# Turning x to channel-major with VectorE's 32x32 block transposes instead of TensorE's

## The chip, the cores and the metric

The kernel runs on one core of a Trainium2 chip. The core has TensorE (matmuls, which write to PSUM), VectorE, ScalarE and GpSimd for work on whole tiles, SyncE (SP), which only issues transfers here, and 16 DMA engines. The time is device microseconds for one execution. Before the change it is 2441.2 us, the median of three runs (2441.2 to 2442.16).

## The reference

x has the shape (4, 4096, 192) in fp32, so 16384 tokens of 192 channels. First a causal convolution over the tokens with 7 taps, whose weights are a softmax and are shared by the 24 channels of each of 8 heads; then two feed-forward layers, each 192 to 2048 to 192:

```
w = exp(weight - max(weight)) / (sum + 1e-9)            # (8 heads, 7 taps)
out[b, s, h, g] = sum over k of w[h, k] * x_pad[b, s + k, h, g]    # six zeros ahead of each sequence
h = out @ moe_w_in;   y = (h - tanh(h)) @ moe_w_out
h = y @ moe2_w_in;    result = (relu(h) * relu(h)) @ moe2_w_out
```

## The kernel before

The tokens are worked in 32 tiles of 512. Channels lie on partitions for the convolution and for the first product of each layer, so each tile of x, which has tokens in rows in memory, has to be turned. The 192 channels make two parts: part 0 has channels 0 to 127, part 1 has channels 128 to 191 twice, on partitions 0 to 63 and 64 to 127 (the second copy carries the low halves later).

All products are made in an fp32 split into a high and a low half (`a_hi` and `a_lo`, `g_hi` and `g_lo`, and the same for the weights), with three products for one. The weights are loaded in four quarters a layer, 896 KB a quarter, and split at the start by GpSimd; the first two quarters' rounding is ScalarE's (`first_weights`).

Order of the work. Every engine has its own list of instructions, written out by hand, and they meet by semaphores. A tile takes 8 steps in layer 1 and 8 in layer 2; a step covers 256 hidden columns. A round `t` has 16 steps `k`: layer 1 of tile t (k = 0 to 7) and layer 2 of it (k = 8 to 15). TensorE runs ahead by two steps: in step k it makes the products into the hidden columns of step k (`into_hidden`) and then those out of the hidden columns of step k - 2 (`out_of_hidden_1`, `out_of_hidden_2`). Between these, for each step, ScalarE makes the tanh or relu (`nonlinear`, L449), VectorE makes g (`make_g`, L608 or L610), ScalarE rounds it (`round_g`, L443 or L462), and VectorE makes the low half (`low_g`, L617). Rounds 2 to 30 are a loop on each engine; rounds 0, 1 and 31 are written out.

The preparation of tile t + 1 is spread over round t:

- SP issues the load of a tile in two DMAs (`x_main`, L181: channels 0 to 127; `x_rest`, L182: channels 128 to 191), tokens on partitions, once the tile before has been turned; then the store of a finished tile.
- In step 4 TensorE turns the tile with an identity matrix (`turn_x`): four transposes of 128x128 for part 0 (L347) and two for part 1 (L350), into `px`, the last two of the four PSUM banks of `py`.
- In step 5 ScalarE copies the turned tile into `x_turn` behind six tokens of halo from the tile before, starts `conv` with the last tap (`copy_x_main`, `copy_x_rest`; L474, L490), and saves the tail.
- In steps 6, 7, 8, 10, 11 and 12 VectorE adds two taps each (`conv_steps`, L647); in steps 13 and 14 ScalarE and VectorE split the result into `a_hi`, `a_lo` and `a_rest`.

At the start tiles 0 and 1 go through this one after the other, without a round around them, while the weights are still being loaded and split. There the turn of tile 0 comes first on TensorE, then that of tile 1; the first convolution step of tile 1 stands ahead of the first `make_g` on VectorE, and the others lie in steps 2 to 6 of tile 0.

Of the kernel before, what the change touches and what calls it, by code (L numbers as in the profile page):

```python
# [51 lines left out]
DMA = 16  # L52


def conv_ffn_ffn(nc, x, weight, w_in_1, w_out_1, w_in_2, w_out_2, out):
# [27 lines left out]
    with ExitStack() as ctx:  # L83
# [15 lines left out]
        ident = sb("ident", [P, P])  # L99
# [8 lines left out]
        x_main = sb("x_main", [P, chunks, P])  # L108
        x_rest = sb("x_rest", [P, chunks, REST])
# [23 lines left out]
        px = py[:, 2:4]  # L133
# [8 lines left out]
        ident_ready = sem("ident_ready")  # L142
# [27 lines left out]
        N_COPIED, N_CONV = 9, 2 * (taps - 1)  # L170
# [5 lines left out]
        def _(sp):  # L176
            def load_x(t):
                if not (isinstance(t, int) and t == 0):
                    sp.wait_ge(x_turned, t)
                rows = x_rows[bass.ds(t * TILE, TILE), :].rearrange("(c p) d -> p c d", p=P)  # L180
                sp.dma_start(x_main[:], rows[:, :, 0:P]).then_inc(x_loaded, DMA)  # L181
                sp.dma_start(x_rest[:], rows[:, :, P:channels]).then_inc(x_loaded, DMA)  # L182

# [37 lines left out]
        def _(pool):  # L221

            nc.gpsimd.memset(ident[:], 0.0).then_inc(ident_ready, 1)
            nc.gpsimd.memset(head_of[:], 1.0).then_inc(head_of_ready, 1)
            pool.wait_ge(ident_ready, 1)
            nc.gpsimd.affine_select(out=ident[:], in_=ident[:], compare_op=ALU.not_equal, fill=1.0, base=0,
                                    pattern=[[-1, P]], channel_multiplier=1).then_inc(ident_ready, 1)
# [41 lines left out]
        def _(pe):  # L269
# [71 lines left out]
            def turn_x(t):  # L341


                pe.wait_ge(x_loaded, (t + 1) * (2 * DMA))
                for c in range(chunks):
                    cols = slice(c * P, (c + 1) * P)
                    nc.tensor.transpose(px[:, 0, cols], x_main[:, c, :], ident[:])  # L347
                for c in range(0, chunks, 2):
                    pair = x_rest[:, c:c + 2, :].rearrange("p c d -> p (c d)")
                    mm = nc.tensor.transpose(px[:, 1, (c // 2) * P:(c // 2 + 1) * P], pair, ident[:])  # L350
                mm.then_inc(x_turned, 1)

            def round_of(t, base):
# [3 lines left out]
                has_next = not (peeled and t == last)  # L357
                for k in range(2, 2 * steps + 2):
# [50 lines left out]

            pe.wait_ge(ident_ready, 2)  # L410
            turn_x(0)
            pe.wait_ge(x_copied, N_COPIED)
            turn_x(1)
# [27 lines left out]
        def _(sc):  # L441
# [22 lines left out]
            def copy_x_main(t):  # L464


                slot = t % per_seq
                sc.wait_ge(x_turned, t + 1)
                if not (isinstance(t, int) and t == 0):
                    sc.wait_ge(tail_saved, t)  # L470
                    sc.wait_ge(in_split, 2 * t - 1)
                copy(x_turn[:, 0, 0:halo], tails[:, 0, bass.ds(slot * halo, halo)], x_copied)
                copy(x_turn[:, 0, halo:halo + TILE], px[:, 0], x_copied)
                nc.scalar.activation(conv[:, 0], px[:, 0], ACT.Copy, scale=taps_of[:, 0, halo:taps]).then_inc(x_copied, 1)  # L474

            def copy_x_rest(t):


                slot = t % per_seq
                if not (isinstance(t, int) and t == 0):  # L480
                    sc.wait_ge(in_split, 2 * t)
                copy(x_turn[:, 1, 0:halo], tails[:, 1, bass.ds(slot * halo, halo)], x_copied)
                for half in range(2):
                    rows = x_turn[REST * half:REST * (half + 1), 1, halo:halo + TILE]
                    rows = rows.rearrange("p (a b t) -> p a b t", b=2, t=P)
                    for odd in range(2):
                        src = px[REST * odd:REST * (odd + 1), 1, 0:TILE // 2].rearrange("p (a t) -> p a t", t=P)
                        copy(rows[:, :, odd, :], src, x_copied)
                sc.wait_ge(x_copied, N_COPIED * (t + 1) - 1)
                nc.scalar.activation(conv[:, 1], x_turn[:, 1, halo:halo + TILE], ACT.Copy,  # L490
                                     scale=taps_of[:, 1, halo:taps]).then_inc(x_copied, 1)
# [80 lines left out]
            copy_x_main(0)  # L572

            first_weights(0)
            copy_x_rest(0)
# [26 lines left out]
        def _(ve):  # L602
# [34 lines left out]
            def conv_steps(t, some):  # L637


                for i in some:  # L640
                    first = isinstance(t, int) and t == 0
                    part, tap = divmod(i, taps - 1) if first else (i % 2, i // 2)
                    if tap == 0:
                        ve.wait_ge(x_copied, N_COPIED * t + (N_COPIED if part else 3))
                    else:
# [3 lines left out]
                        in1=conv[:, part], op0=ALU.mult, op1=ALU.add).then_inc(conv_step, 1)  # L649

# [15 lines left out]
            def round_of(t, base):  # L666
                peeled = isinstance(t, int)
                for k in range(2 * steps):
# [20 lines left out]
                    if k == 9:  # L689
# [16 lines left out]
                                    ALU.mult).then_inc(taps_step, 1)  # L706
            conv_steps(0, range(N_CONV // 2 + 1))
# [3 lines left out]
            conv_steps(1, range(1))  # L711
            for j in range(steps):
# [3 lines left out]
                if 2 <= j < 7:  # L716
                    conv_steps(1, range(2 * j - 2 - (j == 2), 2 * j))
# [33 lines left out]
```

## Time and profile before

| | |
|---|---|
| Time, median of 3 runs | 2441.2 us |
| Profiled execution, span | 2438.6 us |
| TensorE busy | 2408.1 us |
| VectorE busy | 1649.7 us |
| ScalarE busy | 1326.1 us |
| GpSimd busy | 68.1 us |
| DMA packets, bytes | 57377, 32.75 MB |
| Loads of a tile of x | 256 KB and 128 KB |
| Loads of a quarter of the weights | 256 KB, 2 x 128 KB, 384 KB |

The span is that of one profiled execution, from its first to its last instruction; the time of a run has the launch around it, 2.6 us more here. Busy times say what share an engine works, not what it delays: TensorE's instructions overlap, so each one's duration is longer than the step from one start to the next, and the spacing of starts is what counts. Idle time of an engine costs only where another waits for it.

### The profile page before, as it was taken

What the parts mean: (1) busy time and instruction counts of PE and PEld (TensorE: products, weight loads), DVE (VectorE), ACT (ScalarE), POOL (GpSimd) and SP (SyncE); (2) the same over time, 40 slices, a digit from 0 to 9 for tenths busy, and PEclk for the clock granted to TensorE, in tenths of its full rate; (3) what the DMA queues carried; (4) which work ended last, traced back from release to release, by engine and by line L of the source; (5) the groups of instructions that cost most, each with busy time, mean ns of one, the idle gap of its engine ahead of it and who ended that gap; (6) DMA issues with size and microseconds to landing.
All of it is one profiled execution on the core that took longest, in us unless ns stands there. A gap on an engine that the chain in (4) does not pass through costs nothing.

```text
span 2438.6 us, 31544 instructions
## 1 busy us (share of the span) xinstructions
PE 2408.1 (99%) x11972; PEld 2054.2 (84%) x11972; DVE 1649.7 (68%) x1638; ACT 1326.1 (54%) x1640; POOL 68.1 (3%) x57
## 2 busy tenths in 40 slices
PE   6999999999999999999999999999999999999999
PEld 4788888888888888888888888888888888888888
DVE  8767666667666676666667666766667666666655
ACT  4555555555555555555555555555555555555554
POOL 8200000000000000000000000000000000000000
PEclk9999999999999999999999999999999999999999
DMA  4000000000000000000000000000000000000000
GB/s 126 21 13 1 13 13 13 13 13 0 13 13 13 13 0 13 13 13 13 0 13 13 13 13 13 0 13 13 13 13 0 13 13 13 13 7 11 1 7 14
DMA packets 57377, 32.75 MB, mean 13 GB/s; under 512 B 18448, under 2 KB 55312, under 8 KB 57360
## 3 DMA queue, kind: packets, MB, share of 16 engines
q1 hardware_dynamic: 57360, 32.51, 4.6%
q8 instruction: 12, 0.20, 0.0%
q14 instruction: 5, 0.04, 0.0%
HBM read 19.92 MB, written 12.58 MB: 13 GB/s over the span
## 4 chain that ended last, share of the span: by engine, by line
PE 97%; DVE 2%; ACT 0%; issue 0%; DMA 0%; SPq 0%; DVEq 0%; ACTq 0%
PE py L335 16%; PE ph L275 10%; PE ph L284 10%; PE ph L276 10%; PE ph L277 10%; PE ph L285 10%; PE py L337 7%; PE py L318 5%; PE py L315 5%; PE py L316 5%; PE py L317 5%; PE py L314 5%; DVE conv L647 1%; PE py L347 1%; DVE g_lo L617 1%; PE py L350 0%
## 5 line engine op out<-in xcount | busy, mean ns | idle before, releaser
L617 DVE TENSOR_TENSOR g_lo<-g,g_hi 128x1024 fp32r<-128x1024 f32 x512 | 633.5, 1237 | 368.1 <-ACT g_hi L443 239.0
L449 ACT ACTIVATE act<-ph 128x1024 f32<-128x1024 f32 x512 | 525.7, 1027 | 505.9 <-PE ph L285 505.1
L335 PE MATMUL py<-wout,g_hi 128*128 128x384 f32 x2048 | 597.8, 357 | 0.3 <-DVE g_lo L617 0.3
L337 PE MATMUL py<-wout,g_lo 128*128 128x192 f32 x2048 | 512.5, 250 | 0.0
L610 DVE SCALAR_TENSOR_TENSOR g<-ph,act 128x1024 f32<-128x1024 f32 x256 | 313.6, 1225 | 217.0 <-ACT act L449 217.0
L462 ACT ACTIVATE g_hi<-act 128x1024 fp32r<-128x1024 f32 x256 | 272.3, 1064 | 285.8 <-PE py L337 201.2
L608 DVE TENSOR_TENSOR g<-ph,act 128x1024 f32<-128x1024 f32 x256 | 313.3, 1224 | 168.3 <-ACT act L449 168.3
L275 PE MATMUL ph<-a_hi,win 128*128 128x512 f32 x1024 | 413.4, 404 | 6.1 <-DVE a_lo L623 5.4
L284 PE MATMUL ph<-a_rest,win 128*128 128x512 f32 x1024 | 409.2, 400 | 4.1 <-DVE a_rest L630 4.1
L276 PE MATMUL ph<-a_hi,win 128*128 128x512 f32 x1024 | 407.7, 398 | 0.0
L277 PE MATMUL ph<-a_lo,win 128*128 128x512 f32 x1024 | 406.4, 397 | 0.0
L443 ACT ACTIVATE g_hi<-g 128x1024 fp32r<-128x1024 f32 x256 | 271.2, 1059 | 248.4 <-PE py L318 169.6
L285 PE MATMUL ph<-a_rest,win 128*128 128x512 f32 x1024 | 403.6, 394 | 0.0
L337 PEld LDWEIGHTS py<-wout,g_lo 128*128 128x128 f32 x2048 | 390.6, 191 | 10.7
L335 PEld LDWEIGHTS py<-wout,g_hi 128*128 128x128 f32 x2048 | 385.6, 188 | 12.6 <-DVE g_lo L617 0.5
L647 DVE SCALAR_TENSOR_TENSOR conv<-x_turn,taps_of,conv 128x512 f32<-128x512 f32 x384 | 285.4, 784 | 4.7 <-ACT conv L474 4.4
L284 PEld LDWEIGHTS ph<-a_rest,win 128*128 128x128 f32 x1024 | 193.6, 189 | 53.8 <-DVE a_rest L630 4.6
L277 PEld LDWEIGHTS ph<-a_lo,win 128*128 128x128 f32 x1024 | 193.4, 189 | 44.8
L285 PEld LDWEIGHTS ph<-a_rest,win 128*128 128x128 f32 x1024 | 193.5, 189 | 44.3
L275 PEld LDWEIGHTS ph<-a_hi,win 128*128 128x128 f32 x1024 | 193.3, 189 | 41.5 <-issue 6.1
L276 PEld LDWEIGHTS ph<-a_hi,win 128*128 128x128 f32 x1024 | 194.4, 190 | 34.4
L314 PE MATMUL py<-g_hi,wout 128*128 128x512 f32 x512 | 202.8, 396 | 2.7 <-DVE g_lo L617 2.7
(58 smaller groups left out, 1867.3 us busy)
## 6 DMA issues: line engine op xcount, KB each, us to landing
out_y<-y_out SPq DMA_DIRECT2D x32, 384.0 KB, 3.2
x_main<-in_x SPq DMA_DIRECT2D x32, 256.0 KB, 3.0
x_rest<-in_x SPq DMA_DIRECT2D x32, 128.0 KB, 2.9
raw_out<-in_moe_w_out SPq DMA_DIRECT2D x8, 384.0 KB, 4.4
raw_in<-in_moe_w_in SPq DMA_DIRECT2D x8, 256.0 KB, 3.4
raw_in<-in_moe_w_in SPq DMA_DIRECT2D x16, 128.0 KB, 3.7
taps_raw<-in_weight SPq DMA_DIRECT2D x1, 0.2 KB
```

The costliest lines, as they stand in the source:

```text
L275: nc.tensor.matmul(dst, w[:, 0, f], hi[:], start=True, stop=False)
L276: nc.tensor.matmul(dst, w[:, 1, f], hi[:], start=False, stop=False)
L277: nc.tensor.matmul(dst, w[:, 0, f], lo[:], start=False, stop=False)
L284: nc.tensor.matmul(dst, w[:, 2, f], rest[:], start=False, stop=False)
L285: mm = nc.tensor.matmul(dst, w[:, 3, f], rest[:], start=False, stop=True)
L314: nc.tensor.matmul(py[:, 0], w[:, f, 0:P], hi, start=first, stop=False)
L335: nc.tensor.matmul(py[:, c, 0:2 * channels], g_hi[:, j % 2, toks], wout[1][:, f, :], start=f == 0, stop=False)
L337: mm = nc.tensor.matmul(py[:, c, 0:channels], g_lo[:, j % 2, toks], wout[1][:, f, 0:channels], start=False, stop=f == blocks - 1)
L449: nc.scalar.activation(act[:, j % 2], src, ACT.Relu if layer else ACT.Tanh).then_inc(act_ready, 1)
L608: ins = nc.vector.tensor_tensor(g[:, j % 2], src, act[:, j % 2], ALU.subtract)
L610: ins = nc.vector.scalar_tensor_tensor(out=g[:, j % 2], in0=src, scalar=0.0, in1=act[:, j % 2], op0=ALU.max, op1=ALU.mult)
L617: nc.vector.tensor_tensor(g_lo[:, j % 2], g[:, j % 2], g_hi[:, j % 2].bitcast(F32), ALU.subtract).then_inc(g_lo_ready, 1)
```

## The change

The identity matrix, the transposes on TensorE and the copies from PSUM on ScalarE are gone. x is loaded in eight DMAs a tile (four groups of 32 partitions for each part), each of 32 channels (128 bytes) at a stretch, into `x_blocks`, where partition 32q + b holds tokens b, 32 + b, 64 + b, ... and 32 channels of each. VectorE then transposes every 32x32 block of a part in one instruction, straight into `x_turn`, in step 4 of the round and, for tiles 0 and 1, at the start. ScalarE copies the halo, starts `conv` from `x_turn` in SBUF, and saves the tail; for tile 1 all of this now comes ahead of the first tanh, and the first convolution step of tile 1 goes into step 2 of tile 0. TensorE's waits that guarded `px` are replaced by one on `res_ready`.

```
             def load_x(t):
                 if not (isinstance(t, int) and t == 0):
-                    sp.wait_ge(x_turned, t)
-                rows = x_rows[bass.ds(t * TILE, TILE), :].rearrange("(c p) d -> p c d", p=P)
-                sp.dma_start(x_main[:], rows[:, :, 0:P]).then_inc(x_loaded, DMA)
-                sp.dma_start(x_rest[:], rows[:, :, P:channels]).then_inc(x_loaded, DMA)
+                    sp.wait_ge(x_turned, 2 * t)
+                rows = x_rows[bass.ds(t * TILE, TILE), :].rearrange("(j b) d -> b j d", b=SQUARE)
+                for part in range(2):
+                    for q in range(P // SQUARE):
+                        first = (q if part == 0 else P // SQUARE + q % 2) * SQUARE
+                        dst = x_blocks[q * SQUARE:(q + 1) * SQUARE, part, :].rearrange("b (j a) -> b j a", a=SQUARE)
+                        sp.dma_start(dst, rows[:, :, first:first + SQUARE]).then_inc(x_loaded, DMA)
...
-            def turn_x(t):
-                pe.wait_ge(x_loaded, (t + 1) * (2 * DMA))
-                for c in range(chunks):
-                    cols = slice(c * P, (c + 1) * P)
-                    nc.tensor.transpose(px[:, 0, cols], x_main[:, c, :], ident[:])
-                for c in range(0, chunks, 2):
-                    pair = x_rest[:, c:c + 2, :].rearrange("p c d -> p (c d)")
-                    mm = nc.tensor.transpose(px[:, 1, (c // 2) * P:(c // 2 + 1) * P], pair, ident[:])
-                mm.then_inc(x_turned, 1)
...
                         if k == steps + 2:
-                            if has_next:
-                                pe.wait_ge(x_copied, N_COPIED * (t + 2))
-                            else:
+                            if not (peeled and t == 1):
                                 pe.wait_ge(res_ready, 2 * (t - 1))
                             after_mid = t
                         out_of_hidden_2(k - 2 - steps, n - 2, after_mid, first_use=peeled and t == 1)
-                    if k == 4 and has_next and not (peeled and t == 0):
-                        if not (peeled and t == 1):
-                            pe.wait_ge(res_ready, 2 * (t - 1))
-                        else:
-                            pe.wait_ge(x_copied, N_COPIED * (t + 1))
-                        turn_x(t + 1)
...
+            def start_conv(part, t):
                 slot = t % per_seq
                 if not (isinstance(t, int) and t == 0):
                     sc.wait_ge(tail_saved, t)
+                    sc.wait_ge(conv_step, N_CONV * t)
+                    sc.wait_ge(in_split, 2 * t - 1 + part)
+                copy(x_turn[:, part, 0:halo], tails[:, part, bass.ds(slot * halo, halo)], x_copied)
+                sc.wait_ge(x_turned, 2 * t + 1 + part)
+                nc.scalar.activation(conv[:, part], x_turn[:, part, halo:halo + TILE], ACT.Copy,
+                                     scale=taps_of[:, part, halo:taps]).then_inc(x_copied, 1)
...
             def copy_x(t):
-                copy_x_main(t)
-                copy_x_rest(t)
+                start_conv(0, t)
+                start_conv(1, t)
+                save_tail(t)
...
             first_weights(1)
             round_in_main(0)
-            copy_x_main(1)
             round_in_rest(0)
+            copy_x(1)
             for j in range(steps):
...
                 nonlinear(0, j, j)
-                if j == 1:
-                    copy_x_rest(1)
                 round_g(0, j, j)
...
+            def turn_x(t):
+                ve.wait_ge(x_loaded, N_X * (t + 1))
+                if not (isinstance(t, int) and t == 0):
+                    ve.wait_ge(conv_step, N_CONV * t)
+                    ve.wait_ge(tail_saved, t)
+                for part in range(2):
+                    nc.vector.transpose(x_turn[:, part, halo:halo + TILE], x_blocks[:, part, :]).then_inc(x_turned, 1)
...
+                    if k == 4 and not (peeled and t == last):
+                        turn_x(t + 1)
...
+            turn_x(0)
             conv_steps(0, range(N_CONV // 2 + 1))
             low_main(0, conv, in_rounded, in_split, 0)
             conv_steps(0, range(N_CONV // 2 + 1, N_CONV))
             low_rest(0, conv, in_rounded, in_split, 0)
-            conv_steps(1, range(1))
+            turn_x(1)
             for j in range(steps):
...
                 make_g(0, j, j)
                 if 2 <= j < 7:
-                    conv_steps(1, range(2 * j - 2 - (j == 2), 2 * j))
+                    conv_steps(1, range(2 * j - 2 - 2 * (j == 2), 2 * j))
                 low_g(j, j)
```

## Rows read from the trace of the kernel before

**Rows 1.** The page: TensorE's busy time, and the granted clock in 40 slices.

```profile
PE 2408.1 (99%) x11972; PEld 2054.2 (84%) x11972; DVE 1649.7 (68%) x1638; ACT 1326.1 (54%) x1640; POOL 68.1 (3%) x57
...
PEclk9999999999999999999999999999999999999999
```

**Rows 2.** TensorE's waits: us in total, times, longest us; the first.

```profile
PE py L347 <- DMA x_rest<-in_x: 8.9, 2, 8.6
...
```

**Rows 3.** Stretches: length, then busy us and instructions by engine, clock, DMA.

```profile
36.49:67.20 30.71, 25.51 (x106) 19.11 (x104) 30.71 (x23) 11.10 (x13) 30.15 (x21) 1.00 0.34 96
...
1068.00:1142.90 74.90, 74.90 (x377) 64.01 (x375) 50.75 (x51) 41.32 (x52) 0.00 (x0) 1.00 0.04 11
```

**Rows 4.** TensorE in time (start, us) around a turn; all transposes of L347.

```profile
1142.29 0.40 PE L318 MATMUL py<-g_lo,wout 128*128 128x512 f32 x1
1142.52 0.60 PE L347 MATMUL py<-ident,x_main 128*128 128x128 f32 x4
...
1143.41 0.39 PE L276 MATMUL ph<-a_hi,win 128*128 128x512 f32 x1
...
1150.17 0.40 PE L314 MATMUL py<-g_hi,wout 128*128 128x512 f32 x1
...
L347 PE MATMUL py<-ident,x_main x128: 270/272/448, 5.0 to 2266.2; 128*128 128x128 f32 x128
```

**Rows 5.** VectorE, then ScalarE in time, in the same round.

```profile
1133.25 0.68 DVE L623 TENSOR_TENSOR a_lo<-mid,a_hi 128x512 fp32r<-128x512 f32 x1
...
1141.45 1.23 DVE L608 TENSOR_TENSOR g<-ph,act 128x1024 f32<-128x1024 f32 x1 [0.95 <-ACT act L449]
1143.94 1.23 DVE L617 TENSOR_TENSOR g_lo<-g,g_hi 128x1024 fp32r<-128x1024 f32 x1 [1.27 <-ACT g_hi L443]
...
1146.72 0.59 ACT L443 ACTIVATE x_turn<-py 128x512 f32<-128x512 f32 x1
1147.20 0.69 ACT L474 ACTIVATE conv<-py,taps_of 128x512 f32<-128x512 f32 x1
...
1147.87 1.59 ACT L443 ACTIVATE x_turn<-py 64x256 f32<-64x256 f32 x4
```

**Rows 6.** The chain of waits in time: start, us, what.

```profile
1.75 3.09 DMA x_rest<-in_x
...
7.92 0.76 DVE conv L647
...
25.72 0.76 DVE a_rest L630
...
28.63 1.03 ACT act L449
...
69.06 0.70 PE ph L275
```

**Rows 7.** Convolution steps (ns min/median/max); VectorE at 26.50; L647, L608 in 36.49:67.20.

```profile
L647 DVE SCALAR_TENSOR_TENSOR conv<-x_turn,taps_of,conv x384: 739/744/2856, 7.9 to 2304.5; 128x512 f32<-128x512 f32 x192
...
26.50 2.74 DVE L647 SCALAR_TENSOR_TENSOR conv<-x_turn,taps_of,conv 128x512 f32<-128x512 f32 x1
...
36.49:67.20 30.71, 13.96 (x11) 1.00 0.34 96
36.49:67.20 30.71, 6.05 (x5) 1.00 0.34 96
```

**Rows 8.** SP's issues in a round, in time; from issue to landing of x.

```profile
1143.53 0.37 SPq L181 DMA_DIRECT2D x_main<-in_x  x1
1144.09 0.37 SPq L182 DMA_DIRECT2D x_rest<-in_x  x1
...
DMA to landing us min/median/max: 2.7/2.9/7.3
```

**Rows 9.** Stretches as in rows 3: one load of x alone; the start.

```profile
95.50:98.00 2.50, 2.50 (x13) 2.00 (x12) 1.23 (x1) 0.80 (x1) 0.00 (x0) 1.00 0.61 157
...
10.00:12.00 2.00, 0.00 (x0) 0.00 (x0) 1.97 (x2) 1.90 (x7) 1.88 (x1) 1.00 1.07 243
```

More of the change, by code:

```diff
@@ L52 @@
 DMA = 16
+SQUARE = 32
 def conv_ffn_ffn(nc, x, weight, w_in_1, w_out_1, w_in_2, w_out_2, out):
@@ L98, in conv_ffn_ffn @@
         raw_out = sb("raw_out", [P, 2, q_blocks, channels])
-        ident = sb("ident", [P, P])
         taps_raw = sb("taps_raw", [heads, taps])
@@ L106, in conv_ffn_ffn @@
         taps_of = sb("taps_of", [P, 2, taps])
-        x_main = sb("x_main", [P, chunks, P])
-        x_rest = sb("x_rest", [P, chunks, REST])
+        x_blocks = sb("x_blocks", [P, 2, TILE])
         x_turn = sb("x_turn", [P, 2, halo + TILE])
@@ L132, in conv_ffn_ffn @@
         py = ctx.enter_context(nc.psum_tensor("py", [P, 4, TILE], F32))
-        px = py[:, 2:4]
         taps_loaded = sem("taps_loaded")
@@ L141, in conv_ffn_ffn @@
         tails_clear = sem("tails_clear")
-        ident_ready = sem("ident_ready")
         raw_in_loaded = [sem(f"raw_in_loaded{n}") for n in range(2)]
@@ L169, in conv_ffn_ffn @@
         g_used = sem("g_used")
-        N_COPIED, N_CONV = 9, 2 * (taps - 1)
+        N_X, N_COPIED, N_CONV = 8 * DMA, 4, 2 * (taps - 1)
         block = ctx.enter_context(nc.Block())
@@ L221, in _ @@
         def _(pool):
-            nc.gpsimd.memset(ident[:], 0.0).then_inc(ident_ready, 1)
             nc.gpsimd.memset(head_of[:], 1.0).then_inc(head_of_ready, 1)
-            pool.wait_ge(ident_ready, 1)
-            nc.gpsimd.affine_select(out=ident[:], in_=ident[:], compare_op=ALU.not_equal, fill=1.0, base=0,
-                                    pattern=[[-1, P]], channel_multiplier=1).then_inc(ident_ready, 1)
             done = 1
@@ L339, in out_of_hidden_2 @@
                 mm.then_inc(g_used, 1)
-            def turn_x(t):
-                pe.wait_ge(x_loaded, (t + 1) * (2 * DMA))
-                for c in range(chunks):
-                    cols = slice(c * P, (c + 1) * P)
-                    nc.tensor.transpose(px[:, 0, cols], x_main[:, c, :], ident[:])
-                for c in range(0, chunks, 2):
-                    pair = x_rest[:, c:c + 2, :].rearrange("p c d -> p (c d)")
-                    mm = nc.tensor.transpose(px[:, 1, (c // 2) * P:(c // 2 + 1) * P], pair, ident[:])
-                mm.then_inc(x_turned, 1)
             def round_of(t, base):
                 peeled = isinstance(t, int)
-                has_next = not (peeled and t == last)
                 for k in range(2, 2 * steps + 2):
@@ L408, in _ @@
             mm.then_inc(taps_spread, 1)
[L410 to L413, printed above, removed]
             pe.wait_ge(in_split, 1)
@@ L462, in round_g @@
                     nc.scalar.activation(g_hi[:, j % 2], act[:, j % 2], ACT.Square).then_inc(g_hi_ready, 1)
-            def copy_x_main(t):
+            def start_conv(part, t):
                 slot = t % per_seq
-                sc.wait_ge(x_turned, t + 1)
                 if not (isinstance(t, int) and t == 0):
                     sc.wait_ge(tail_saved, t)
[L471 to L474, printed above, removed]
@@ L476, in copy_x_rest @@
-            def copy_x_rest(t):
-                slot = t % per_seq
[L480 to L491, printed above, removed]
+                    sc.wait_ge(conv_step, N_CONV * t)
@@ L492, in copy_x_rest, with save_tail @@
+                    sc.wait_ge(in_split, 2 * t - 1 + part)
[3 more added lines that the diff above has]
+                                     scale=taps_of[:, part, halo:taps]).then_inc(x_copied, 1)
+            def save_tail(t):
+                slot = t % per_seq
                 copy(tails[:, :, bass.ds(slot * halo + halo, halo)], x_turn[:, :, TILE:TILE + halo], tail_saved)
@@ L571, in _ @@
             sc.wait_ge(taps_ready, 1)
-            copy_x_main(0)
+            start_conv(0, 0)
             first_weights(0)
-            copy_x_rest(0)
+            start_conv(1, 0)
+            save_tail(0)
             first_weights(1)
             round_in_main(0)
-            copy_x_main(1)
             round_in_rest(0)
+            copy_x(1)
             for j in range(steps):
@@ L643, in conv_steps @@
                     if tap == 0:
-                        ve.wait_ge(x_copied, N_COPIED * t + (N_COPIED if part else 3))
+                        ve.wait_ge(x_copied, N_COPIED * t + 2 * (part + 1))
                     else:
```

## Prediction

> **What bounds the kernel now.** First the busy times and the slices of the span [rows 1]: TensorE is busy for 2408.1 of 2438.6 us, and the granted clock stands at 9 tenths or more in every slice. Busy alone isn't proof, so next TensorE's own waits, of which there are seven kinds [rows 2]: the largest comes to 8.9 us in all, in two pieces, and its name is a load of the start. Third, the stretches [rows 3]: a round in the middle is 74.90 us long and TensorE works 74.90 us of it, while VectorE has 50.75 and ScalarE 41.32; so in the rounds whatever TensorE no longer does comes off the time. Between 36.49 and 67.20 us it is the other way round: VectorE works 30.71 of 30.71 us, GpSimd 30.15 (it splits the weights), and TensorE 25.51. So the kernel has two bounds: a start of some 69 us that hangs on VectorE, and then 2360 us that hang on TensorE. The chain of waits shows the same [rows 6]: loads, ScalarE and mostly VectorE at first, and from TensorE's first product of tile 1's `a_hi` at 69.06 on, matmuls nearly to the end.
>
> The time is made against this execution: 2438.6 us of span, and 2441.2 us as the median of the three runs, so 2.6 us lie around the span; I keep them unchanged.
>
> **TensorE in the rounds (removed).** A turn is 4 + 2 transposes. In the round shown [rows 4] L318 starts at 1142.29 and the transposes 0.23 us later, at 1142.52, where without them L275 would start. L276, the second product behind them, starts at 1143.41; without them it would come one rhythm of 0.233 us behind L275, at 1142.755. Each turn therefore takes 1143.41 - 1142.755 = 0.655 us of the bound. Their busy time (0.27 each, six of them [rows 4]) would say 1.63 us and is not the measure, because matmuls overlap. 128 transposes of L347 stand in the trace, four for each of the 32 tiles; tiles 0 and 1 are turned in the start, tiles 2 to 31 in rounds 1 to 30. That is 30 x 0.655 = 19.65 us less. No new wait takes the place: TensorE's waits on `x_copied` go, and at the third step of layer 2 it waits instead for `res_ready` of two tiles ago, which `sum_res` has raised in step 1 of the same round, nine steps earlier.
>
> **VectorE in the rounds (added).** Two block transposes of 128x512 come in step 4, between `make_g` and `low_g`. No transpose of VectorE stands in the trace. The nearest rows are its other fp32 operations of that shape: `a_lo` 0.68, and the convolution step 0.744 as the median and 2.856 at the longest, in the start [rows 5, 7]. I take 0.70 (a block transpose reads one operand, `a_lo` two), so 1.4 us a tile. `make_g` of step 4 starts at 1141.45 and takes 1.23, and `low_g` starts at 1143.94, when ScalarE's `g_hi` is there: about 1.3 us of free time [rows 5]. What is late next: `low_g` would move by 0.1 us, and its result (from 1145.17 on) is read by L314 only at 1150.17 [rows 4, 5]. There are 5.0 us to spare, so the addition costs nothing up to 1.3 + 5.0 = 6.3 us for both, 3.1 us for one. Behind the waiting instruction on VectorE stand `low_g` of step 4 and `make_g` of step 5; the waits in front of the transposes (the load, the convolution and tail of the previous tile) were met in the round before. ScalarE waits for the turn before its two `conv` starts in step 5, three microseconds later.
>
> **ScalarE.** The copies out of PSUM go: 0.59 + 1.59 us between 1146.72 and 1149.46 [rows 5], some 2.1 us of each step 5. It isn't the bound there, so I count nothing. In the start they go too, in step 1, and there `g_hi` waits for VectorE's `g` in any case.
>
> **The loads.** Two DMAs a tile become eight, each of 512 runs of 128 bytes: 4096 packets instead of 1024, and 512 KB instead of 384 KB. In a round SP issues them right after the turn of the tile before; eight issues at the spacing of 0.56 us [rows 8] take 4.5 us, `store_y` behind them moves by 3.4 us, and a whole round is left for landing and for the store. I cost this at nothing. The price of a packet: the 1024 packets of one tile (512 and 256 bytes) held the 16 engines for 0.61 x 2.50 us [rows 9], 16 x 1.525 us / 1024 = 23.8 ns of one engine each. For 128 bytes I bound it by 12 ns (half, as if bytes counted alone) and 48 ns (twice, as if small runs cost extra), and take about 16, since the same row already mixes two sizes.
>
> By the Trainium skill's page "DMA: Bandwidth & Descriptors", Specifications, a transfer under 512 B is done as a read-modify-write and falls below line rate; by that rule, taken as a doubling of the row's price (an estimate), tile 0 would land near 15 us and the sum be near 2432. The row doesn't show a doubling for its 256-byte half.
>
> **The start, tile 0.** Before: the load was issued at 1.28 and 1.75, landed at 4.84, TensorE turned, ScalarE copied, and VectorE's first convolution step began at 7.92 [rows 6], 3.08 us after landing. After: eight issues at 0.56 us spacing from 1.28 on, so the last at 5.2; 2.9 us to land [rows 8] gives 8.1. By packets, the first of the eight lands at 1.28 + 2.9 = 4.2 and the other seven need 3584 packets / 16 engines x 16 ns = 3.6 us more, 7.8; at 23.8 ns 9.5. I take 8.5. Then one transpose 0.70, ScalarE's scaled copy 0.69, and two hand-overs of 0.08: the convolution begins at 10.05, 2.1 us later. The weights are issued behind the eight loads, 6 x 0.56 = 3.4 us later than before, so ScalarE's first rounding and GpSimd move by about as much as VectorE does.
>
> **The start, tile 1.** Before, VectorE ran one convolution step of tile 1 at 26.50, which it had time for: `make_g` could not begin before tanh's end at 28.63 + 1.03 = 29.66 [rows 6, 7]. After, this place holds the two transposes (1.4 us, covered by the same wait), and the convolution step goes into step 2, into the stretch where VectorE is never idle. There a step costs 13.96 / 11 = 1.27 us, because two-operand work on VectorE is slowed beside GpSimd, whereas `g<-ph,act`, with one operand in PSUM, keeps its 6.05 / 5 = 1.21 [rows 7]. So +1.27. ScalarE now makes both `conv` starts and the tail before the first tanh: 0.70 + 0.70 + 0.2 + 0.72 + 0.2 = 2.5 us after `a_rest` is done, where tanh began 2.15 after it [rows 6], so +0.35. If the transposes are slowed beside GpSimd to the longest step's 2.856, the two add 4.3 us. The start so moves by 2.1 + 0.35 + 1.27 = 3.7 us, and all of that goes into the end, since nothing behind 69 us has slack on TensorE.
>
> **Sum.** 2441.2 - 19.65 + 3.7 = 2425.3 us.
>
> **Rivals.**
> *A dearer start (A).* Packets of 40 ns: tile 0 lands at 4.2 + 9.0 = 13.2, 4.7 us later than assumed, 2430.0; with the slowed transposes as well 2434.3. For it: the queue was already moving 243 GB/s between 10 and 12 us [rows 9]. Against: the 23.8 ns of larger packets.
>
> *The load becomes the bound of the start (B), slower.* Tile 0's landing moves the whole start, and tile 1's load queues behind it and two quarters of the weights (two times 896 KB at the 243 GB/s of the row, 7.5 us [rows 9]). At 70 ns a packet, tile 0 lands at 4.2 + 15.7 = 19.9 and the convolution starts 13.5 us late; tile 1 lands at 19.9 + 7.5 + 17.9 = 45.3 against a need at 26.5 + 13.5 = 40.0, 5.3 more; with 1.6 for the rest that is 20.4, and the 19.65 us are gone: from about there on the change is a loss. At 113 ns, 29 us a tile, tile 0 lands at 29.5, 23 us late, and tile 1 at 66 against 49.5, 16 more: 2462. Such a rate stays hidden in the rounds, which have 74 us. Against it: it needs three to five times the packet price that the trace shows for 256 and 512 bytes.
>
> The Trainium skill, "VectorE: DVE Perf Modes", The three transpose paths, warns that a plain DMA copy that turns data by access-pattern strides is 19x slower than the crossbar's; 19 times the row's 1.525 us would be the 29 us of B (an estimate). Here both sides run 128 bytes at a stretch and VectorE does the turning, so I give it little.
>
> *The transposes are slow (C).* At 4 us each they exceed the 6.3 us by 1.7, TensorE waits 30 times: 2441.2 - 19.65 + 51 + 3.7, over 2470. The gain is gone from 3.4 us each on. Against: no VectorE operation of this shape takes over 0.75 us without GpSimd beside it, and in the rounds GpSimd is idle.
>
> *The rounds don't shorten (D).* Another engine takes up the 0.655 us, and only the start's loss is left: 2444.9. Against: VectorE would be at 52 of 74 us, ScalarE at 39.
>
> **How the numbers follow.** Forecast 0.78 (2423 to 2428 by itself), A 0.13, B 0.03, C 0.02, D 0.04. The low end, 2421.5, is a start that loses nothing; the high end, 2432, takes in most of A. I count 0.2%, 4.9 us, as what can be told from no change: faster is the forecast and A, 0.91; same is D and the milder part of B, 0.05; slower is the rest, 0.04.
>
> **What would show it.** The spacing of SP's x loads from round to round at 74.24 instead of 74.89 us; no TensorE waits after the start; 64 transposes on VectorE near 0.70 us; some 155,700 packets; ScalarE's busy time down by about 70 us (32 x 2.18); the first product of tile 1's `a_hi` near 72.8 instead of 69.06. I am wrong if that product comes before 70 or after 79, if rounds keep 74.9 us, or if TensorE waits for `g_lo` in them.

## The result, and the profile after

The changed kernel takes 2422.16 us, the median of three runs (2422.11 to 2422.25), against 2441.2: 19.0 us less, a ratio of 0.9922 with a 95% interval of 0.9904 to 0.9939. The forecast was 2425.3, the range 2421.5 to 2432.0. The profiled execution took 2422.11 us with a span of 2420.1, 18.5 us shorter than the span of before.

The page of the changed kernel: busy times (us, share, instructions), then the packets. They answer to [rows 1].

```profile
PE 2385.6 (99%) x11780; PEld 2033.9 (84%) x11780; DVE 1691.5 (70%) x1702; ACT 1263.4 (52%) x1480; POOL 67.5 (3%) x55
...
DMA packets 158753, 36.95 MB, mean 15 GB/s; under 512 B 136208, under 2 KB 156688, under 8 KB 158736
```

TensorE has 22.5 us less to do, ScalarE 62.7 less, VectorE 41.8 more, and there are 2.8 times as many packets. None of these is the gain. That stands in the rounds: one round of the changed kernel, and the stretch of the start, in the columns of [rows 3].

```profile
1062.00:1136.24 74.24, 74.24 (x369) 63.40 (x369) 52.16 (x54) 39.35 (x46) 0.00 (x0) 1.00 0.06 12
...
36.49:67.20 30.71, 26.52 (x110) 19.98 (x108) 30.09 (x23) 10.58 (x12) 30.23 (x21) 1.00 0.38 112
```

A round is 74.24 us instead of 74.90, with TensorE at work for all of it. SP's loads of x (start, us of issuing, count) show the same spacing from round to round. First the load of before that the one at 1143.53 [rows 8] followed by 74.90 us, then those of the changed kernel:

```profile
1068.63 0.37 SPq L181 DMA_DIRECT2D x_main<-in_x  x1
```

```profile
1061.78 4.11 SPq L182 DMA_DIRECT2D x_blocks<-in_x  x8
...
1136.02 4.10 SPq L182 DMA_DIRECT2D x_blocks<-in_x  x8
...
1284.50 4.10 SPq L182 DMA_DIRECT2D x_blocks<-in_x  x8
```

Three periods in 222.72 us. TensorE's waits (total us, times, longest) are only those of the start and of the first rounds, as the prediction wanted; the wait on the load of x [rows 2] is gone:

```profile
PE ph L271 <- DVE a_lo L578: 17.8, 2, 13.4
PE ph L280 <- DVE a_rest L585: 4.6, 1, 4.6
PE py L381 <- DVE taps_soft L670: 3.7, 1, 3.7
PE py L310 <- DVE g_lo L572: 2.9, 3, 2.2
```

VectorE in step 4 of a round, which answers to [rows 5]: the two transposes fill the gap between `make_g` (L563) and `low_g` (L572). Behind them all transposes of the kernel with their durations (ns, min/median/max), and the time from issue to landing of one eighth of a tile:

```profile
1059.13 1.23 DVE L563 TENSOR_TENSOR g<-ph,act 128x1024 f32<-128x1024 f32 x1 [0.94 <-ACT act L420]
1060.27 1.30 DVE L612 STREAM_TRANSPOSE x_turn<-x_blocks 128x512 f32<-128x512 f32 x2
1061.62 1.22 DVE L572 TENSOR_TENSOR g_lo<-g,g_hi 128x1024 fp32r<-128x1024 f32 x1
```

```profile
L612 DVE STREAM_TRANSPOSE x_turn<-x_blocks x64: 668/686/712, 7.2 to 2248.7; 128x512 f32<-128x512 f32 x64
...
DMA to landing us min/median/max: 1.9/2.2/5.7
```

The start, on VectorE of the changed kernel; [rows 6, 7] are its counterpart:

```profile
7.17 1.30 DVE L612 STREAM_TRANSPOSE x_turn<-x_blocks 128x512 f32<-128x512 f32 x2 [3.65 <-DMA x_blocks<-in_x]
8.68 7.68 DVE L602 SCALAR_TENSOR_TENSOR conv<-x_turn,taps_of,conv 128x512 f32<-128x512 f32 x7 [0.20 <-ACT conv L443]
17.22 0.81 DVE L578 TENSOR_TENSOR a_lo<-conv,a_hi 128x512 fp32r<-128x512 f32 x1 [0.87 <-ACT a_hi L414]
...
26.12 1.42 DVE L585 TENSOR_TENSOR a_rest<-conv,a_rest 64x512 fp32r<-64x512 f32 x1 [0.70 <-ACT a_rest L414]
27.57 1.30 DVE L612 STREAM_TRANSPOSE x_turn<-x_blocks 128x512 f32<-128x512 f32 x2
30.79 1.22 DVE L563 TENSOR_TENSOR g<-ph,act 128x1024 f32<-128x1024 f32 x1 [1.92 <-ACT act L420]
...
39.73 6.53 DVE L602 SCALAR_TENSOR_TENSOR conv<-x_turn,taps_of,conv 128x512 f32<-128x512 f32 x4
46.18 1.62 DVE L572 TENSOR_TENSOR g_lo<-g,g_hi 128x1024 fp32r<-128x1024 f32 x1
```

Tile 0 lands at 7.15 instead of 4.84, but the convolution begins at 8.68 instead of 7.92, only 0.76 later: one transpose and ScalarE's start of `conv` take 1.5 us where TensorE's turn and the copies took 3.1. TensorE's first product of tile 1 (start, us, its idle time) then comes 1.13 us later than the 69.06 of [rows 6]:

```profile
70.19 0.76 PE L271 MATMUL ph<-a_hi,win 128*128 128x512 f32 x1 [4.32 <-DVE a_lo L578]
```

So the spans should differ by 30 x 0.655 = 19.65 less 1.13, which is 18.52, and 18.5 was measured.

### The profile page after: what moved, and what is told of

It reads as the page before. It is cut to its first block, busy times and chain, and to the rows that moved or that the text cites. A ratio compares the mean times of both kernels' runs of the same rounds, so it can differ in the third digit from the quotient of the medians.

```text
span 2420.1 us, 31592 instructions
## 1 busy us (share of the span) xinstructions
PE 2385.6 (99%) x11780; PEld 2033.9 (84%) x11780; DVE 1691.5 (70%) x1702; ACT 1263.4 (52%) x1480; POOL 67.5 (3%) x55
## 2 busy tenths in 40 slices
DMA packets 158753, 36.95 MB, mean 15 GB/s; under 512 B 136208, under 2 KB 156688, under 8 KB 158736
## 4 chain that ended last, share of the span: by engine, by line
PE 97%; DVE 2%; ACT 0%; SPq 0%; issue 0%; DMA 0%; DVEq 0%; ACTq 0%
PE py L331 16%; PE ph L271 10%; PE ph L280 10%; PE ph L272 10%; PE ph L273 10%; PE ph L281 10%; PE py L333 7%; PE py L314 5%; PE py L311 5%; PE py L313 5%; PE py L312 5%; PE py L310 5%; DVE conv L602 1%; DVE g_lo L572 1%; DVE g L563 0%
## 5 line engine op out<-in xcount | busy, mean ns | idle before, releaser
L572 DVE TENSOR_TENSOR g_lo<-g,g_hi 128x1024 fp32r<-128x1024 f32 x512 | 631.1, 1233 | 270.9 <-ACT g_hi L414 140.1
L563 DVE TENSOR_TENSOR g<-ph,act 128x1024 f32<-128x1024 f32 x256 | 313.4, 1224 | 204.7 <-ACT act L420 204.7
L271 PE MATMUL ph<-a_hi,win 128*128 128x512 f32 x1024 | 411.2, 402 | 18.5 <-DVE a_lo L578 17.8
L414 ACT ACTIVATE g_hi<-g 128x1024 fp32r<-128x1024 f32 x256 | 271.4, 1060 | 248.4 <-PE py L314 210.6
```

Source lines behind the costliest of these rows:

```text
L271: nc.tensor.matmul(dst, w[:, 0, f], hi[:], start=True, stop=False)
L563: ins = nc.vector.tensor_tensor(g[:, j % 2], src, act[:, j % 2], ALU.subtract)
L572: nc.vector.tensor_tensor(g_lo[:, j % 2], g[:, j % 2], g_hi[:, j % 2].bitcast(F32), ALU.subtract).then_inc(g_lo_ready, 1)
```

## The experiments

Two theories on the rounds: TensorE's turn held each round up by 0.655 us and VectorE's transposes are free (T), or another engine sets the rounds. Two on the start: VectorE's order of work sets the first product of tile 1, so what is added there is paid (S), or GpSimd's splitting of the weights sets it and swallows additions (L). Single executions, unless intervals are given; line numbers are those of each kernel.

**The six transposes of TensorE put back**, as dead work on the identity, where they stood; everything else as changed.

```
...
+                    if k == 4 and not (peeled and t in (0, last)):
+                        if not (peeled and t == 1):
+                            pe.wait_ge(res_ready, 2 * (t - 1))
+                        for c in range(chunks):
+                            nc.tensor.transpose(py[:, 2, c * P:(c + 1) * P], ident[:], ident[:])
+                        for c in range(2):
+                            nc.tensor.transpose(py[:, 3, c * P:(c + 1) * P], ident[:], ident[:])
```

> The changed kernel, with the six fp32 transposes given back to TensorE as dead work: in step 4 of rounds 1 to 30, behind the old wait on res_ready, four into one PSUM bank and two into the next, from the identity matrix, read by nobody. VectorE still turns x. Theory (the rounds hang on TensorE alone, and a turn holds it for 0.655 us): the spacing of x loads goes from 74.24 back to 74.89 us, and the time from 2422.2 to 2422.2 + 30 x 0.655 = 2441.8. Rival (the gain came from the copies taken off ScalarE or from the waits on x_copied taken off TensorE): the rounds stay near 74.24 us and the time near 2422.

2442.58 us, where the kernel of before took 2442.68 on the same chip. SP's loads in this kernel:

```profile
1070.85 4.11 SPq L184 DMA_DIRECT2D x_blocks<-in_x  x8
1145.75 4.11 SPq L184 DMA_DIRECT2D x_blocks<-in_x  x8
...
1295.55 4.11 SPq L184 DMA_DIRECT2D x_blocks<-in_x  x8
```

The spacing is 74.90 again, with the new loads, VectorE's transposes and the shorter list of ScalarE all still in place. TensorE's transposes alone are the whole gain of a round. Of the 20.3 us by which its span is longer than that of the changed kernel, 19.65 are the rounds and 0.68 the start, where the first product of tile 1 is at 70.87.

**Six and ten more transposes in step 4**, chained one behind the other, to measure the room there. The second kernel has 10 where this one has 6.

```
...
                         turn_x(t + 1)
+                        ve.wait_ge(x_turned, 2 * (t + 2))
+                        for i in range(6):
+                            if not (peeled and t == 1 and i == 0):
+                                ve.wait_ge(spare_done, 6 * (t - 1) + i)
+                            nc.vector.transpose(spare[:], x_turn[:, 0, halo:halo + TILE]).then_inc(spare_done, 1)
```

> The changed kernel with six more block transposes on VectorE behind the two of step 4, rounds 1 to 30, into a spare tile, each waiting for the one before: eight in all, 1.30 + 6 x 0.70 = 5.5 us. Theory (VectorE has room in step 4: in the changed kernel make_g of step 4 ends at 1060.27 and low_g has to be done when TensorE reads it, about 1067.2, which leaves 5.6 us for transposes): nothing, 2422 to 2424. Rival (work on VectorE in step 4 costs the round part of its length, and the two transposes already do): 6 x 0.70 x 30 = 126 us more at full price, 2548.

> As turn_more6, with ten more transposes, twelve in all, 1.30 + 10 x 0.70 = 8.3 us, 2.7 more than the room of 5.6 us in step 4. Theory: TensorE now waits for g_lo at L314's place in each of the 30 rounds, 2.7 x 30 = 80 us more, 2480 to 2520. Rival (the room is much larger than reckoned, since later steps can take up the delay): below 2430.

With six more 2430.43 us. The spacing of the loads is 74.43, 0.19 over that of the changed kernel, so 5.7 of the 8.3 us are the rounds; the rest comes from the start (SP's load at 97.91 is at 99.08 here, 1.17 later) and a wait of 1.28 for `g_lo` in round 1. VectorE in step 4:

```profile
1065.30 1.29 DVE L614 STREAM_TRANSPOSE x_turn<-x_blocks 128x512 f32<-128x512 f32 x2
1066.72 4.45 DVE L651 STREAM_TRANSPOSE spare<-x_turn 128x512 f32<-128x512 f32 x6
1071.09 1.18 DVE L574 TENSOR_TENSOR g_lo<-g,g_hi 128x1024 fp32r<-128x1024 f32 x1
```

All eight hold VectorE for 5.79 us, and TensorE loses 0.19 us a round: the room is about 5.6 us, as this expectation had it, and not the 6.3 of the prediction. The expectation missed because a chained transpose costs 0.74 instead of 0.70, which makes 5.79 of its 5.5, and because it counted nothing ahead of the rounds. With ten more 2572.85 us. TensorE's first wait, and one round, of that kernel:

```profile
PE py L312 <- DVE g_lo L574: 91.5, 33, 4.3
```

```profile
1048.77:1127.70 78.93, 76.01 (x369) 64.41 (x369) 58.91 (x64) 39.35 (x46) 0.00 (x0) 0.98 0.06 12
...
1056.00:1060.00 4.00, 2.74 (x7) 2.16 (x8) 2.81 (x4) 1.63 (x2) 0.00 (x0) 0.67 0.00 0
```

This is what the rival of slow transposes would look like: a wait for `g_lo` in every round. It costs more than its length. Of the 4.69 us by which this round is longer, 2.92 are idle; in the other 1.77 TensorE works more slowly, since behind the wait the granted clock is 0.67 between 1056 and 1060 (1.2 GHz for a part of it, instead of 2.4). The expected 2480 to 2520 counted the wait alone. Other rounds of this kernel are up to 80.2 us long.

**The first weights ahead of tile 0** on SP's queue, and their rounding first on ScalarE.

```
...
-            load_x(0)
-            load_weights(0)
+            load_weights(0, only_in=True)
+            load_x(0)
+            load_weights(0, only_out=True)
...
-            start_conv(0, 0)
-            first_weights(0)
+            first_weights(0)
+            start_conv(0, 0)
```

> The changed kernel with the three loads of the first quarter of the input weights issued ahead of the eight loads of tile 0, and ScalarE rounding that quarter ahead of tile 0's first conv start. Tile 0 is then loaded some 1.6 us later, GpSimd can start some 4 us earlier. Theory S (the start is VectorE's chain, added up): the first product of tile 1's a_hi moves from 70.19 to about 71.8, the time to 2423.8. Theory L (VectorE and GpSimd run in lockstep on a port they share, and GpSimd's own 67 us of work set the end of the start): GpSimd's second quarter waits for its load until about 16.6 instead of 18.6, so the product comes about 2 us earlier, near 68, the time near 2420.

2427.93 us. GpSimd begins at 7.54, four us earlier than in the changed kernel, and yet the first product of tile 1 is 5.4 us later:

```profile
75.55 0.77 PE L274 MATMUL ph<-a_hi,win 128*128 128x512 f32 x1 [5.16 <-DVE a_lo L581]
```

L is refuted: an earlier GpSimd doesn't end the start earlier. S misses too: the convolution began 2.16 us later (10.84), and 5.4 came of it.

**GpSimd held back** until VectorE has done seven steps of the first convolution.

```
+                if n == 0:
+                    pool.wait_ge(conv_step, 7)
```

> The changed kernel with GpSimd held until the seventh convolution step, at about 14.2 instead of 11.51 us. VectorE's list is unchanged. Theory S (VectorE's chain decides, and gets its first steps without GpSimd beside it): the first product of tile 1's a_hi at 70.2 or up to 2 us earlier, the time 2420 to 2422. Theory L (GpSimd's 67 us of work decide): 2.7 us later, near 72.9, the time near 2424.9.

2421.94 us. VectorE:

```profile
8.70 5.35 DVE L604 SCALAR_TENSOR_TENSOR conv<-x_turn,taps_of,conv 128x512 f32<-128x512 f32 x7 [0.20 <-ACT conv L445]
...
29.07 1.23 DVE L565 TENSOR_TENSOR g<-ph,act 128x1024 f32<-128x1024 f32 x1 [1.92 <-ACT act L422]
```

GpSimd starts at 14.13 instead of 11.51. Without it beside them seven convolution steps take 5.35 us and not 7.68; `make_g` comes 1.72 us earlier (29.07 against 30.79), the first product 0.89 earlier (69.30). Again against L, and within what S expected. By the Trainium skill, "SBUF — State Buffer", Who interferes with whom, a VectorE instruction with two inputs in SBUF contends with a GpSimd instruction that reads SBUF, and one with at most one such input, outside the 2-port modes, does not. The trace agrees: the two-input convolution step goes from 0.76 to as much as 2.88 us, while `g<-ph,act` keeps 1.21 and the pair of transposes 1.30, at 27.57 with GpSimd at work as at 1060.27 without.

**The moved convolution step put back** ahead of the first `make_g`.

```
             turn_x(1)
+            conv_steps(1, range(1))
...
-                    conv_steps(1, range(2 * j - 2 - 2 * (j == 2), 2 * j))
+                    conv_steps(1, range(2 * j - 2 - (j == 2), 2 * j))
```

> The changed kernel with the first convolution step of tile 1 put back ahead of the first make_g, behind the two transposes of tile 1, as the kernel before had it; step 2 has three steps again. Theory S (VectorE's chain adds up, and the moved step costs its mean of 1.27 us there): the first product of tile 1's a_hi moves from 70.19 to about 68.9, the time to 2420.9. Theory L (lockstep with GpSimd, which takes up most of a step): 0 to 0.5 us, 2421.7 to 2422.2.

2422.31 us.

```profile
29.43 1.26 DVE L602 SCALAR_TENSOR_TENSOR conv<-x_turn,taps_of,conv 128x512 f32<-128x512 f32 x1 [0.20 <-ACT conv L443]
31.15 1.22 DVE L563 TENSOR_TENSOR g<-ph,act 128x1024 f32<-128x1024 f32 x1 [0.46 <-ACT act L420]
```

The first product is at 70.50, so 39.35 us behind this `make_g`; in the changed kernel the distance is 70.19 - 30.79 = 39.40. The step that was moved costs 0.05 us at most, though VectorE works through the whole stretch: the term of 1.27 is refuted. (The loads of tile 0 landed 0.36 later in this execution, hence the later times.)

**1.4 us of one-input work, or two two-input adds,** put between the convolution and `low_g` in step 3 of tile 0. The code is that of the first kernel; the second has a `tensor_tensor` with `ALU.add` of the two parts of `x_turn` in place of the transpose.

```
...
+                if j == 3:
+                    for i in range(2):
+                        if i:
+                            ve.wait_ge(spare_done, 1)
+                        nc.vector.transpose(spare[:], x_turn[:, 0, 0:TILE]).then_inc(spare_done, 1)
```

> The changed kernel with two more block transposes (one SBUF operand) on VectorE in step 3 of tile 0, ahead of low_g, into a spare tile. Theory S: 1.3 to 1.4 us later, first product of tile 1's a_hi near 71.5, time 2423.5. Theory L (one-operand work fits beside GpSimd's and is hidden in VectorE's waits for it): 0 to 0.3 us, below 2422.6.

> The changed kernel with two more two-operand additions (128x512, both from SBUF) on VectorE in step 3 of tile 0, ahead of low_g, into a spare tile. Theory S: 2 x 1.27 = 2.5 us later, time 2424.7. Theory L (the length is GpSimd's, VectorE's two-operand work fits into its gaps as long as there are any): under 1 us, below 2423.2; a middle way, each adding its uncontended 0.7, gives 1.4.

2426.97 and 2427.24 us, both beyond S and far beyond L. VectorE with the transposes; the same operations in the changed kernel stand behind it:

```profile
51.60 1.45 DVE L690 STREAM_TRANSPOSE spare<-x_turn 128x512 f32<-128x512 f32 x2
52.97 3.12 DVE L574 TENSOR_TENSOR g_lo<-g,g_hi 128x1024 fp32r<-128x1024 f32 x1
...
71.96 2.82 DVE L580 TENSOR_TENSOR a_lo<-conv,a_hi 128x512 fp32r<-128x512 f32 x1
```

```profile
51.07 2.05 DVE L572 TENSOR_TENSOR g_lo<-g,g_hi 128x1024 fp32r<-128x1024 f32 x1
...
68.30 1.75 DVE L578 TENSOR_TENSOR a_lo<-conv,a_hi 128x512 fp32r<-128x512 f32 x1
```

1.45 us of work make the first product 4.7 us later (74.93; 0.5 of it were there before the addition, by the `make_g` of step 3 at 48.26 against 47.73). The transposes aren't slowed themselves, but operations behind them meet other operations of GpSimd than before: `low_g` takes 3.12 instead of 2.05, `a_lo` 2.82 instead of 1.75. GpSimd's operations under these two, first with the transposes and then in the changed kernel:

```profile
52.65 2.35 POOL L253 TENSOR_TENSOR win<-raw_in,win 128x1024 fp32r<-128x1024 f32 x1
...
71.04 3.20 POOL L253 TENSOR_TENSOR win<-raw_in,win 128x1024 fp32r<-128x1024 f32 x1
```

```profile
50.55 1.50 POOL L248 CAST win<-raw_in 128x1024 fp32r<-128x1024 f32 x1
...
67.39 2.11 POOL L258 TENSOR_TENSOR wout<-raw_out,wout 128x512 fp32r<-128x512 f32 x1
```

In both kernels `low_g` ends 1.1 us behind the end of the GpSimd operation that it met (1.09 and 1.07), and `a_lo` 0.54 and 0.55 behind; what differs is how late that operation ends. The two adds took 4.30 us and made the first product 5.2 later. From this a third theory: in the start VectorE and GpSimd take turns operation by operation, and an edit shifts which ones meet. An addition can then cost nothing (the moved step) or three times its length, and a gain can be lost in the same way.

**ScalarE rounds tile 0 before the second quarter of the weights.** In the changed kernel VectorE idles 0.87 us before 17.22, since ScalarE's `a_hi` stands behind weights that land at 15.5.

```
-            first_weights(1)
-            round_in_main(0)
+            round_in_main(0)
+            first_weights(1)
```

> The changed kernel with ScalarE rounding a_hi of tile 0 ahead of the second quarter of the weights (first_weights(1)) instead of behind it; nothing else. In the changed kernel that quarter's load lands at 15.50, a_hi is made at 16.58 and VectorE's a_lo follows at 17.22, after 0.87 us of idle time. Theory (the start's further 0.3 us and more come from the later weight load, through ScalarE's order): a_lo at 16.3, the first make_g of tile 0 near 29.9 to 30.5 instead of 30.79, the time 2421.3 to 2422.0. Rival (VectorE's steps behind it wait for the same GpSimd operations as before): make_g stays within 0.1 us of 30.79. How much of it arrives at the first product of tile 1's a_hi (70.19) neither says closely, as the two engines' phase there moved the start by -0.9 to +5.4 us in the runs so far.

2422.10 us. `a_lo` begins at 16.38 instead of 17.22 and takes 1.76 instead of 0.81; the first `make_g` is at 30.90, 0.11 later (the rival had at most 0.1 of a change), and the first product at 70.28. The gain is gone within one operation, as the third theory has it.

**Tile 0 over two queues:** three of its eight loads issued by ScalarE.

```
...
+                        if 4 * part + q < 8 - by_scalar:
+                            sp.dma_start(dst, rows[:, :, first:first + SQUARE]).then_inc(x_loaded, DMA)
...
+            for q in range(1, 4):
+                ...
+                sc.dma_start(dst, rows[:, :, first:first + SQUARE]).then_inc(x_loaded, DMA)
```

> The changed kernel with three of tile 0's eight loads issued on ScalarE's queue at once, five on SP; all else alike. Theory (the eight issues in a row set when tile 0 lands and when the weights come): the last issue ends at 3.9 instead of 5.35, tile 0 lands near 5.6 instead of 7.15, the weights 1.6 us earlier, the first convolution step near 7.1 instead of 8.68, the first make_g near 29.3, the time near 2420.6 if the phase stays as it is. Rival (the packets of the DMA engines, not the issues, set the landing): tile 0 lands at 6.5 or later and the time stays within 0.5 us of 2422.2.

Tile 0 lands at 6.65, 0.5 earlier and not the 1.5 of the theory: on the landing and on the time it is the expectation's rival that came out. The last issue of x now ends at 3.77 instead of 5.35, but the DMA engines are fuller meanwhile (their share and GB/s are the last two values; the share adds up the times of the packets, so it can pass 1). This kernel, then the changed one:

```profile
2.50:5.00 2.50, 0.32 (x2) 0.35 (x2) 0.61 (x4) 1.41 (x3) 0.03 (x1) 1.00 1.19 176
```

```profile
2.50:5.00 2.50, 0.99 (x4) 0.92 (x4) 0.59 (x4) 0.51 (x4) 0.03 (x1) 1.00 0.75 118
```

So on one queue the issues hold tile 0 back, but only by about half a microsecond; with the issues 1.6 us sooner, the engines are the likely limit.

The convolution begins at 8.18, the first product comes at 69.65, 0.54 earlier; and the time is 2422.14 us, no less. TensorE in this kernel and then in the changed one, us by us (columns as in [rows 3]; the granted clock is the third value from the end):

```profile
67.00:68.00 1.00, 0.00 (x0) 0.00 (x0) 1.00 (x2) 1.00 (x3) 1.00 (x1) 0.82 0.00 0
68.00:69.00 1.00, 0.00 (x0) 0.00 (x0) 1.00 (x1) 0.65 (x1) 1.00 (x2) 0.50 0.00 0
73.00:74.00 1.00, 1.00 (x3) 0.77 (x3) 0.92 (x1) 0.00 (x0) 1.00 (x2) 0.50 0.00 0
```

```profile
68.00:69.00 1.00, 0.00 (x0) 0.00 (x0) 1.00 (x2) 1.00 (x2) 1.00 (x1) 1.00 0.00 0
73.00:74.00 1.00, 1.00 (x5) 0.81 (x4) 0.37 (x1) 0.53 (x1) 1.00 (x1) 0.77 0.00 0
```

TensorE is idle from 65.4 to 69.65 in the one and from 65.9 to 70.19 in the other. With two queues the clock falls to 0.50 (1.2 GHz) already in the idle time and is back only after 74; in the changed kernel it falls with the first product and is back in the slice before. TensorE's 21st product, counted from that first one, is at 76.58 and 76.42: the 0.54 us are gone, and 0.16 more, as the spans say (2420.3 and 2420.1). Holding GpSimd back ends the same way: first product 0.89 us earlier, the 21st 0.10 earlier (76.32), the span 0.1 shorter.

**The last two together,** ScalarE's order and the two queues.

> round_first and two_queues together, as the candidate that could beat both kernels. If the two add up: first make_g near 28.7, time near 2420. If the phase between VectorE and GpSimd slips, as in the runs with work added to step 3: up to 2426.

2422.08 us, median of five runs (2420.99 to 2422.43), against 2441.23 for nine of the kernel before: ratio 0.9919, interval 0.9905 to 0.9932. The first `make_g` is at 30.09, where 28.7 was expected if the two added up, the first product at 69.47, the 21st at 76.44. The five runs lie on both sides of the changed kernel's 2422.16: neither this version nor any other here that was meant to shorten the start is shown to be faster.

## Why the prediction was right, and where a term was off

**The rounds: right.** 0.655 us was read as the delay of the second product behind the turn and not from the transposes' busy time; the spacing went from 74.90 to 74.24, and back to 74.90 with the transposes alone put back. The dead transposes of TensorE settle it against the rival in which another engine takes up the gain.

**VectorE's transposes: right in price, the room too large.** 0.686 us as the median against 0.70. The room is 5.6 us and was put at 6.3. The difference is the turn itself: the prediction read the room from a round in which TensorE's transposes still stood between `make_g` and the reader of `g_lo`. From the start of `make_g` to that reader it was 1150.17 - 1141.45 = 8.72 us [rows 4, 5]; in the changed kernel it is 1067.20 - 1059.13 = 8.07, which is 0.65 less.

```profile
1067.20 0.40 PE L310 MATMUL py<-g_hi,wout 128*128 128x512 f32 x1
```

Two transposes need 1.3, so it made no difference, but the point from which slow transposes lose lies nearer than the prediction said, and by the kernel with ten more the loss past it is dearer than the wait.

**ScalarE and the packets: near.** 62.7 us less on ScalarE against about 70; 158,753 packets against some 155,700. The 3,072 more are 16 for each DMA added: the three DMAs on ScalarE's queue counted 1584 packets for their 1536 runs of 128 bytes.

**The start: the mis-sized term, 1.13 us instead of 3.7.** The time is 3.1 us under the forecast and within 0.7 of the low end of the range, which stood for a start that loses nothing. The first product at 70.19 is just past the 70 before which the prediction called itself wrong; in the kernel with the step put back the landing alone differed by 0.36, more than that margin, so this sign was passed by luck. Three pieces make the difference.

Tile 0's landing. The prediction took 8.5, from eight issues at 0.56 us, 2.9 us to land and 16 ns a packet. The eight were issued in 4.06 us (0.51 each), an eighth lands in 2.2 us, and the last was in at 7.15. The packets added nothing here: between 1062.50 and 1066.00 one load of x keeps the 16 engines busy for 0.68 of the time at 108 GB/s, so 108 x 3.5 / 0.128 = 2950 packets in 0.68 x 3.5 x 16 = 38.1 us, 13 ns each, near the lower bound of 12.

```profile
1062.50:1066.00 3.50, 3.50 (x16) 2.82 (x15) 1.57 (x2) 3.27 (x7) 0.00 (x0) 1.00 0.68 108
```

By bytes that is dearer than before (0.10 against 0.06 ns a byte, with 23.8 ns for 384 on the average [rows 9]), but on one queue the issue of the DMAs is the limit: 4.06 us, where 4096 packets at 13 ns on 16 engines make 3.3 (an estimate from these rows). The packets stand close behind, as the two queues showed. From landing to the convolution the prediction had 1.55 us, and 1.53 were measured; the +2.1 became +0.76. Rivals A and B, with 40 ns a packet and more, fall with the same row. By the Trainium skill's page "DMA: Bandwidth & Descriptors", Specifications, a transfer under 512 B falls below line rate. By bytes the trace agrees (0.10 against 0.06 ns); the doubled price of a packet, which the prediction estimated from that, is not borne out: 128-byte packets cost about half of what the larger ones did.

ScalarE's two starts of `conv` ahead of tanh, +0.35. The first tanh starts at 29.76, 2.22 us behind the end of `a_rest`; before it was 2.15. The durations in the sum overlap by about 0.1 us each, and VectorE's transposes took 0.65. It became +0.07.

The moved convolution step, +1.27, is the step that failed in kind and not only in size. In step 2 it does show: the four convolution steps and `low_g` there take 8.15 us (6.53 + 1.62 in the rows of the start above), where three and `low_g` took 7.13 in the trace of before, and the `make_g` behind them comes 1.67 us later than before. One step on it is 1.13, and stays so. With it put back nothing is won. The prediction added mean durations as if VectorE's list were a sum; it is a list whose operations wait for GpSimd's, and lengths under that turn-taking don't add. That it came out at nothing here was luck of phase, since 1.45 us in step 3 cost 4.2 to 4.7. The remaining 0.3 us (0.76 at the convolution, 1.06 at the end of `a_rest`) is the balance of the first convolution and its split: seven steps took 7.68 us instead of 8.58 and `a_lo` 0.81 instead of 1.21, but VectorE waited 0.87 for `a_hi`, and `a_rest` took 1.42 instead of 0.75.

One reading of the prediction was off without effect: behind 69.06 us TensorE's part is 2438.6 - 69.06 = 2369.5 us, not 2360.

What stays open: which operation meets which can be read from a trace afterwards, but no rule found here would have told it ahead. Nor do the runs tell why the clock fell during TensorE's idle time in some kernels and only at its first product in others with the same 4.2 to 4.3 us of idleness.

## What to carry to other kernels

Price what leaves the bound engine by the delay of the next instruction in the stream, not by its busy time, and look for a gap on the engine that takes it over, with the room until its next result is read. Many small DMAs on one queue cost first by the spacing of their issues; set the packets' price beside it, since here it stood close behind. Where VectorE and GpSimd share a stretch, don't add durations: give an edit there a range from nothing to three times its length and more, and measure it.

## What the runs showed of the hardware that was not expected

- A load of 4096 packets of 128 bytes, in eight DMAs, is issued in 4.1 us and keeps the engines at 0.68 of their time; the landing of one is 2.2 us. With three of the eight on a second queue the engines were at 1.19, and the load landed 0.5 us earlier, not 1.6.
- VectorE's 128x512 fp32 transpose is 0.686 us, and not slowed by GpSimd; six in a dependent chain take 0.74 each.
- 1.45 us of VectorE work beside GpSimd delayed the start by up to 4.7 us, and a whole convolution step moved there by at most 0.05.
- An earlier first product after an idle time gained nothing: 0.54 us earlier, with the clock at 0.50 until 74 us, left the 21st product 0.16 us later. Likewise a wait of 2.92 us in each round cost 4.69.
